# Attention with scores as three fp32r products on row halves, left-over keys with zero rows, and four buffers of probabilities

**Trace summary.** The page is one execution under the profiler, slowest core; times in us unless marked ns, Lnnn a source line. Parts: engine busy times, 40 slices in busy tenths (PEclk is TensorE's granted clock), DMA queues, the critical chain, the costliest instruction groups (busy, mean ns, idle before and its releaser), DMA issues.

```text
span 1091.4 us, 17758 instructions
## 1 busy us (share of the span) xinstructions
PE 1001.7 (92%) x6404; PEld 847.0 (78%) x6405; DVE 469.0 (43%) x988; ACT 412.6 (38%) x734; POOL 181.0 (17%) x120
## 2 busy tenths in 40 slices
PE   5999999999960598999999989999999999999996
PEld 3555555555530498999999989999999999999996
DVE  6888888888854122333333443122212212221211
ACT  4666666666650124554444442111112111111111
POOL 1111112121107003332433231010100100100101
PEclk9999999999985598999999999999999999999999
DMA  3122221224205615354554440000000001000000
GB/s 139 62 91 65 68 86 56 85 65 166 106 1 196 211 47 201 123 208 178 212 203 178 183 171 3 28 29 29 29 1 29 31 1 30 29 1 1 30 1 29
DMA packets 24711, 92.74 MB, mean 85 GB/s; under 512 B 4221, under 2 KB 12029, under 8 KB 21978
## 3 DMA queue, kind: packets, MB, share of 16 engines
q1 hardware_dynamic: 15306, 55.60, 14.7%
q0 software_dynamic: 4320, 30.45, 7.3%
q10 hardware_dynamic: 5040, 6.06, 1.6%
HBM read 76.65 MB, written 15.45 MB: 84 GB/s over the span
## 4 chain that ended last, share of the span: by engine, by line
PE 61%; issue 3%; DMA 2%; DVE 2%; POOL 1%; ACTq 1%; ACT 1%; SPq 0%; POOLq 0%; DVEq 0%
PE bank L897 16%; PE bank L898 15%; PE bank L899 15%; PE bank L1023 4%; PE bank L1025 4%; PE bank L1024 4%; POOL ordered_rows L765 1%; PE bank L958 1%; DMA rows<-ordered_rows 1%; ACTq L852 1%; DMA tile_y<-ordered_yT 1%; DMA ordered_rows<-work,pos_int 0%; ACTq L1079 0%; POOL out L1221 0%; DVE logits L679 0%
## 5 line engine op out<-in xcount | busy, mean ns | idle before, releaser
L897 PE MATMUL bank<-tile_y_hi,weights_hi 128*128 128x384 f32 x576 | 193.8, 336 | 3.1 <-DVE tile_y_lo L1144 2.8
L898 PE MATMUL bank<-tile_y_lo,weights_hi 128*128 128x384 f32 x576 | 193.8, 337 | 0.0
L899 PE MATMUL bank<-tile_y_hi,weights_lo 128*128 128x384 f32 x576 | 193.6, 336 | 0.0
L1159 DVE TENSOR_TENSOR ab<-bank,a_sb 128x384 f32<-128x384 f32 x72 | 40.1, 558 | 301.9 <-ACT a_sb L1091 301.9
L1091 ACT COPY a_sb<-bank 128x384 f32<-128x384 f32 x72 | 34.5, 480 | 317.0 <-PE bank L899 317.0
L412 ACT ACTIVATE exp<-scores,negmax_tau 128x576 f32<-128x576 f32 x144 | 103.2, 741 | 80.7 <-DVE negmax_tau L479 80.5
L1195 POOL TENSOR_TENSOR weights_lo<-weights_raw,weights_hi 128x1024 fp32r<-128x1024 f32 x36 | 86.1, 2394 | 203.7 <-ACT weights_hi L1049 188.2
L256 PE MATMUL scores<-qk 64*128 64x288 f32 (+1 forms) x640 | 101.3, 448 | 17.1 <-DVE probs L501 9.9
L479 DVE TENSOR_REDUCE negmax_tau<-scores 128x1 f32<-128x576 f32 x144 | 104.8, 755 | 27.4 <-PE scores L256 25.4
L897 PEld LDWEIGHTS bank<-tile_y_hi,weights_hi 128*128 128x128 f32 x576 | 108.1, 188 | 6.5 <-DVE tile_y_lo L1144 3.1
L898 PEld LDWEIGHTS bank<-tile_y_lo,weights_hi 128*128 128x128 f32 x576 | 108.0, 187 | 3.1
(11 more groups left out here) (149 smaller groups left out, 1668.5 us busy)
## 6 DMA issues: line engine op xcount, KB each, us to landing
weights_raw<-in_w POOLq DMA_DIRECT2D x10, 2048.0 KB, 7.9
weights_raw<-in_w SPq DMA_DIRECT2D x10, 2048.0 KB, 7.8
qk<-in_qk SPq DMA_DIRECT2D x15, 1008.0 KB, 4.9
rows<-ordered_rows SPq DMA_DIRECT2D x9, 684.0 KB
values<-in_vg SPq DMA_DIRECT2D x16, 360.0 KB, 3.0
tile_y<-ordered_yT SPq DMA_DIRECT2D x6, 768.0 KB, 5.3
ordered_yT<-y ACTq DMA_DIRECT2D x7, 540.0 KB, 5.1
ordered_yT<-y ACTq DMA_DIRECT2D x2, 684.0 KB, 4.1
```

What stands on the lines that cost most here:

```text
L897: nc.tensor.matmul(out, wh, ah, start=first, stop=False)
L898: nc.tensor.matmul(out, wh, al, start=False, stop=False)
L899: return nc.tensor.matmul(out, wl, ah, start=False, stop=last)
```

**Old kernel.**

| | before |
|---|---|
| time, median of 3 runs | 1092.14 us (1091.58 to 1094.92) |
| time of the profiled execution | 1093.15 us |
| its span | 1091.4 us |
| TensorE (PE) busy | 1001.7 us, 92% |
| VectorE (DVE) busy | 469.0 us, 43% |
| ScalarE (ACT) busy | 412.6 us, 38% |
| GpSimd (POOL) busy | 181.0 us, 17% |
| granted TensorE clock, mean | 0.968 |

**Computes.**

```python
def _attn_ref(q, k, v, tau):
    scale = 1.0 / np.sqrt(q.shape[-1])
    scores = scale * np.matmul(q, k.transpose(0, 1, 3, 2))
    thresh = np.max(scores, axis=-1, keepdims=True) - tau
    scores = np.where(scores >= thresh, scores, -1000000000.0)
    scores = scores - np.max(scores, axis=-1, keepdims=True)
    attn = np.exp(scores)
    attn = attn / (np.sum(attn, axis=-1, keepdims=True) + 1e-09)
    return np.matmul(attn, v).astype(np.float32)

def reference(...):
    attn_out = _attn_ref(...)                     # (4, 8, 576, 64)
    x = attn_out.transpose(0, 2, 1, 3).reshape(B * S, H * D)
    x = _moe_ref(x=x, ...)
    return _moe2_ref(x=x, ...)
```

**Patch.** Queries and keys arrive in a raw buffer. GpSimd scales the queries there. ScalarE copies the 2080 columns in three pieces, rounded to fp32r (`hi`), and GpSimd subtracts that from the raw values (`lo`). For the first pair VectorE does the scaling and the subtractions. A score product becomes three fp32r products (hi x hi, hi x lo, lo x hi), accumulated in PSUM. In the straddle unit, both heads' 64 queries are padded with zero columns to 128, and their six products accumulate in one bank. The left-over values get zero rows, so that their product contracts over all 128 rows. The straddle's transpose and the last head unit contract over 128 rows too. The probabilities have four buffers in place of two, one for each chunk. The addition of 1e-9 becomes a reduction over two columns.

```diff
@@ -39,9 +39,12 @@
 PAIRS = B * H // 2
 TWINS = PAIRS // 2
 HALF = S // 2
-QK = S + HALF
 CH = 4
-VG = (2 * CH + 1) * D
+Q1 = S + 2 * D
+KEYS = Q1 + CH * P
+QK = KEYS + 3 * HALF
+SPLITS = ((0, Q1), (Q1, KEYS), (KEYS, QK))
+VG = (2 * CH + 2) * D
 UW = D + E
 UNITS = 9
 SLOT = 6
...
@@ -99,28 +102,35 @@
         def sem(name):
             return ctx.enter_context(nc.semaphore(name))
-        qk = [buf(f"qk{i}", [P, 2 * QK + HALF]) for i in range(2)]
+        raw = [buf(f"raw_qk{i}", [P, QK]) for i in range(2)]
+        hi = [buf(f"qk_hi{i}", [P, QK], F32R) for i in range(2)]
+        lo = [buf(f"qk_lo{i}", [P, QK], F32R) for i in range(2)]
         vals = [buf(f"values{i}", [P, VG + 2 * UW]) for i in range(2)]
         expd = [buf(f"exp{i}", [P, S]) for i in range(2)]
-        probs = [buf(f"probs{i}", [P, 2 * S]) for i in range(2)]
+        probs = [buf(f"probs{i}", [P, 2 * S]) for i in range(CH)]
         straddle = buf("probs_straddle", [P, S])
         probsT = [buf(f"probsT_sb{i}", [P, CH, 2, S]) for i in range(2)]
         tailT = [buf(f"tailT_sb{i}", [P, S]) for i in range(2)]
         heads = buf("headsT_sb", [P, S])
         negmax = buf("negmax_tau", [P, SLOT, 2])
         thresh = buf("thresh", [P, SLOT])
-        rowsum = [buf(f"rowsum{i}", [P, UNITS]) for i in range(2)]
+        rowsum = [buf(f"rowsum_eps{i}", [P, UNITS, 2]) for i in range(2)]
         recip = buf("recip", [P, UNITS])
         tau = buf("tau_sb", [P, 1])
         ident = consts[:, C_ID:C_ID + P]
-        s_first = [sem(f"first_qk_loaded{i}") for i in range(2)]
+        s_first = [sem(f"first_qk_loaded{i}") for i in range(3)]
         s_qk = [sem(f"qk_loaded{i}") for i in range(2)]
         s_val = [sem(f"values_loaded{i}") for i in range(2)]
         s_tau = sem("tau_loaded")
         s_tau6 = sem("tau_beside_negmax")
         s_scaled1 = sem("first_q_scaled")
         s_scaled = sem("q_scaled")
+        s_hi1 = sem("first_hi_ready")
+        s_hi = sem("hi_ready")
+        s_split1 = sem("first_lo_ready")
+        s_split = sem("lo_ready")
+        s_eps = sem("eps_beside_rowsums")
         s_turn = sem("pool_turn")
         s_pturn = sem("tensor_turn")
         s_scores = sem("scores_ready")
...
@@ -162,7 +172,7 @@
         def masked(g):
             b, u, c, i = unit(g)
-            return straddle[:, :] if u == UNITS - 1 else probs[c % 2][:, i * S:(i + 1) * S]
+            return straddle[:, :] if u == UNITS - 1 else probs[c][:, i * S:(i + 1) * S]
         def score_cols(g):
...
@@ -184,10 +194,12 @@
             @block.sync
             def _(sp):
-                def load_qk(p, b):
-
-                    at_least(sp, s_scores, UNITS * (p - 1))
-                    sp.dma_start(qk[b][:, :], io["qk"][bass.ds(p, 1)].rearrange("o k c -> k (o c)")
+                def load_raw(p, b):
+
+                    if isinstance(p, int) and p == 2:
+                        sp.wait_ge(s_split1, 3)
+                    at_least(sp, s_split, 3 * (p - 2))
+                    sp.dma_start(raw[b][:, :], io["qk"][bass.ds(p, 1)].rearrange("o k c -> k (o c)")
                                  ).then_inc(s_qk[b], 16)
                 def load_values(p, b):
...
@@ -198,37 +210,42 @@
                 def twin(t):
                     if isfirst(t):
-                        sp.dma_start(qk[0][:, 0:QK], io["qk"][0, :, 0:QK]).then_inc(s_first[0], 16)
+                        sp.dma_start(raw[0][:, 0:Q1], io["qk"][0, :, 0:Q1]).then_inc(s_first[0], 16)
                         sp.dma_start(tau[:, :], io["tau"]).then_inc(s_tau, 16)
-                    load_qk(2 * t + 1, 1)
+                    load_raw(2 * t + 1, 1)
                     load_values(2 * t, 0)
                     if isend(t):
                         sp.dma_start(w_raw[:, 0:8, :], io["w"][0, :, 0:8]).then_inc(s_raw1, 16)
                     else:
-                        load_qk(2 * t + 2, 0)
+                        load_raw(2 * t + 2, 0)
                     load_values(2 * t + 1, 1)
                 run(sp, twin)
             @block.gpsimd
             def _(pool):
-                def scale(p, b):
+                def split(p, b):
                     if b == 0:
                         pool.wait_ge(s_qk[0], (p // 2) * 16)
                     else:
                         pool.wait_ge(s_qk[1], (p // 2 + 1) * 16)
-
-                    at_least(pool, s_rec, 2 * (p - 1))
                     pool.sem_inc(s_turn, 1)
-                    q = qk[b][:, 0:2 * QK].rearrange("k (i c) -> k i c", i=2)[:, :, 0:S]
-                    nc.gpsimd.tensor_scalar(q, q, SCALE, None, ALU.mult).then_inc(s_scaled, 1)
+                    nc.gpsimd.tensor_scalar(raw[b][:, 0:KEYS], raw[b][:, 0:KEYS], SCALE, None,
+                                            ALU.mult).then_inc(s_scaled, 1)
+                    for n, (c0, c1) in enumerate(SPLITS):
+
+                        if n == 0:
+                            pool.wait_ge(s_scaled, p)
+                        pool.wait_ge(s_hi, 3 * (p - 1) + n + 1)
+                        pool.sem_inc(s_turn, 1)
+                        nc.gpsimd.tensor_tensor(lo[b][:, c0:c1], raw[b][:, c0:c1], hi[b][:, c0:c1].bitcast(F32),
+                                                ALU.subtract).then_inc(s_split, 1)
                 def twin(t):
-                    if isend(t):
-
+                    split(2 * t + 1, 1)
+                    if not isend(t):
+                        split(2 * t + 2, 0)
+                    else:
                         pool.dma_start(w_raw[:, 8:16, :], io["w"][0, :, 8:16]).then_inc(s_raw2, 16)
-                    scale(2 * t + 1, 1)
-                    if not isend(t):
-                        scale(2 * t + 2, 0)
                 run(pool, twin)
             @block.tensor
...
@@ -239,22 +256,21 @@
                     if isinstance(p, int) and p == 0:
                         if u < 2:
-                            pe.wait_ge(s_scaled1, u + 1)
+                            pe.wait_ge(s_split1, u + 2)
                     elif u == 0:
-                        pe.wait_ge(s_scaled, p)
+                        pe.wait_ge(s_split, 3 * p)
                     at_least(pe, s_probs, 2 * UNITS * t + g - 1)
-                    if u == UNITS - 1:
-                        pe.sem_inc(s_pturn, 1)
-                    for i in ((i,) if u < UNITS - 1 else (0, 1)):
-                        q0 = i * QK + c * P
-                        q1 = q0 + (P if u < UNITS - 1 else D)
-                        k0 = 2 * QK if u == UNITS - 1 and i == 1 else i * QK + S
-                        out = slice(0, P) if u < UNITS - 1 else slice(i * D, (i + 1) * D)
+                    if u < UNITS - 1:
+                        parts = ((i * Q1 + c * P, KEYS + i * HALF),)
+                    else:
+                        parts = ((CH * P, KEYS), (CH * P + D, KEYS + 2 * HALF))
+                    steps = [(q0, k0, x, y) for q0, k0 in parts for x, y in ((hi, hi), (hi, lo), (lo, hi))]
+                    for n, (q0, k0, x, y) in enumerate(steps):
                         for j in range(2):
                             rows = slice(j * D, (j + 1) * D)
-                            last = nc.tensor.matmul(score_cols(g)[out, j * HALF:(j + 1) * HALF], qk[b][rows, q0:q1],
-                                                    qk[b][rows, k0:k0 + HALF], start=True, stop=True)
+                            last = nc.tensor.matmul(score_cols(g)[:, j * HALF:(j + 1) * HALF], x[b][rows, q0:q0 + P],
+                                                    y[b][rows, k0:k0 + HALF], start=(n == 0), stop=(n == len(steps) - 1))
                     last.then_inc(s_scores, 1)
                 def transpose(t, g):
...
@@ -272,7 +288,7 @@
                         at_least(pe, s_norm, 4 * (p - 1))
                         at_least(pe, s_evt, 2 * p if b == 1 else 2 * p - 1)
-                    nc.tensor.transpose(extra_ps[:, c * P:(c + 1) * P], probs[c % 2][:, CH * P:CH * P + P],
+                    nc.tensor.transpose(extra_ps[:, c * P:(c + 1) * P], probs[c][:, CH * P:CH * P + P],
                                         ident).then_inc(s_tt, 1)
                 def straddle_tail(p, b):
...
@@ -283,9 +299,8 @@
                         at_least(pe, s_hev, 2 * p)
                     pe.sem_inc(s_pturn, 1)
                     for i in range(2):
-                        rows = slice(i * D, (i + 1) * D)
-                        last = nc.tensor.matmul(straddle_bank(p, b)[rows, 0:D], straddle[rows, CH * P:S],
-                                                consts[rows, C_ID + i * D:C_ID + (i + 1) * D], start=True, stop=True)
+                        last = nc.tensor.matmul(straddle_bank(p, b)[i * D:(i + 1) * D, 0:D], straddle[:, CH * P:S],
+                                                consts[:, C_ID + i * D:C_ID + (i + 1) * D], start=True, stop=True)
                     last.then_inc(s_tt, 1)
                 def product(p, b, n):
...
@@ -308,14 +323,10 @@
                             pe.wait_ge(s_hev, 2 * p + 1)
```

(88 more changed lines are left out.)

**Effect.** Faster: a run takes 0.82% less time than it did.

| | before | after |
|---|---|---|
| time, median of 7 runs each | 1091.72 us (1090.48 to 1098.9) | 1083.13 us (1082.1 to 1087.45) |
| ratio, 95% interval | | 0.9918 (0.9896 to 0.9941) |
| span of the profiled execution | 1091.4 us | 1080.4 us |
| first score product starts | 6.26 us | 9.21 us |
| first operation behind attention (the sum of the gate's logits) | 318.24 us | 311.67 us |

The kernel is 8.6 us faster, less than half of the 19 us that was forecast. The last row of the table is the measure for all that follows: it marks the end of the stage that the change touches. There the two profiled executions differ by 6.6 us.

A forecast was written before the change was run, and what follows sets the result against it. TensorE was taken to bound attention. Cheaper scores would save 25 to 29 us, late exponentials leave 20 to 23 us of that, and the start lose 2.5 us: 1073 us predicted, range 1056 to 1094.

The forecast's parts named there:

- The term of the scores: Attention, scores of two units: six slots, 0.83 us at most instead of 1.17; over 72 steps 25 to 29 us less.
- TensorE sets the pace: Attention stage, to about 300 us: TensorE, busy 98.03 of 100 us, limits it; VectorE 83.68, ScalarE 65.38.
- 3.8 to 3.85 us instead of 3.75: Attention step length: ScalarE's added copies make some exponentials late, leaving 20 to 23 us won.
- cost nothing that I can read: Zero rows in attention's left-over values: no cost, as a product's shape changes, not its columns.
- a short wait of VectorE: Attention: four buffers of probabilities take this wait away; no size given.
- The start: Before the first score product: copies and differences come ahead of it, 2.5 us lost.
- The strongest rival: Attention scores: row halves do not overlap, twelve slots take 1.5 to 1.7 us, kernel about 1120 us; slower overall 0.15.

**Why the prediction was wrong.**

The direction was right, and the size was not: 19 us forecast, 8.6 us measured. The main cause of the measured gain is not the fp32r products, on which the forecast rested. It is the two smaller parts, the zero rows (left-over values padded so that their products use all 128 rows) and the four buffers of probabilities. The kernel before with only these two, and fp32 scores as ever, measured 1083.6 us (7.2 us less than the kernel before beside it, ratio 0.9934), the whole change 1083.13 us (8.6 us less, ratio 0.9918). In attention, which ended at 318.24 us before, the zero rows alone brought the end to 315.81 us, the four buffers alone to 314.69 us, both to 312.82 us, and the whole change to 311.67 us. That as much as 8.6 us came out is luck, as seen from the forecast: the part that it relied on, the fp32r scores with the copies and the later start that they need, is worth 1.15 us at the end of attention, and 5.4 us came from two parts that it had put at nothing or left without a price.

- **The term of the scores, "0.35 to 0.4 us less a step". This is the step that failed.** The forecast gave the scores of two units "six slots, 0.83 us at most" in place of 1.17 us, in all 72 steps. Six pairs of fp32r products take 0.13 us each, with both row halves side by side, as was assumed. But the first pair holds the array 0.24 us, and the transposes follow 0.22 us after the start of the last pair: 0.99 us, a gain of 0.18 us at best. Where the scores start behind a wait for VectorE's mask, it was 1.33 us against 1.42 to 1.43 us, a gain of 0.09 to 0.10. Over nine steps (one turn of the attention loop, a twin) the groups of scores took 11.13 us with fp32r against 11.73 us with fp32 and both smaller parts: 0.60 us less, where the forecast comes to 3.2 to 3.6. The loop became 0.45 us shorter by it. What the 0.24 us of a first pair consists of stays open: it also shows where a unit starts behind a wait with no change of tiling ahead of it.
- **The unit of both heads' last 64 queries (the straddle), which the sum left out.** It was treated like any other unit. Before, its four small products ran in the four quarters of the array, and the group with it took 1.33 to 1.34 us. Now it has six pairs, and the group takes 1.39 us, or 1.67 us where it stands second. With three of the six pairs left out attention ended 3.2 us earlier.
- **"TensorE sets the pace", by its busy share.** This was read from 98.03 busy microseconds in 100. It holds for some steps only. With two of every three fp32r score products left out, TensorE was spared 5.2 us a twin (40 pairs of 0.13 us) and the loop became 2.36 us shorter; its products' idle time before VectorE's mask grew from 3.3 to 14.4 us between 100 and 280 us. The scores have two banks of PSUM, and the second unit of a step cannot start before VectorE's second mask, 0.74 us behind the first. The section Performance Expectations of Trainium Kernel Development and Optimization, in the Trainium skill, calls matmul busy time a bad metric for the distance to the limit because matmuls are pipelined. The traces agree: 98.03 us before and 98.25 us of 100 after, with other work in them.
- **ScalarE, for whose late exponentials the forecast took "3.8 to 3.85 us instead of 3.75" a step.** Wrong. With its copies and GpSimd's differences cut to two columns attention ended at 311.55 instead of 311.67 us, and no step of the steady loop moved by more than 0.04 us. A likely reason, read from the program and not tested, is that the copies' results are wanted some steps later, so that a full step can pass work on.
- **The zero rows: "cost nothing that I can read".** They gave 2.4 us. It was read from the columns, and columns were not what a left-over product cost: a 128x64 product after a 128x64 one starts 0.10 us sooner (0.53 us against 0.63) than a 64x64 one does.
- **The four buffers: "a short wait of VectorE".** It was named and not priced, and was the largest single part, 3.6 us alone. Once in nine steps the mask waited 0.46 us for a transposition that stands behind the longest piece of TensorE's work, TensorE then waited 0.23 us for the mask, and the step took 4.07 us where it takes 3.57 us without.
- **The start: 2.5 us lost.** It was 2.95 us (9.21 instead of 6.26 us).
- **The strongest rival, no overlap of fp32r products on row halves.** It did not occur, with pairs 0.13 us apart.

Taken together for attention: the two smaller parts 5.4 us, the fp32r products 4.0 us from the first score on, the later start -2.9 us beside the kernel with both smaller parts, 6.6 us in all. Of the 8.6 us between the medians, 2 us are not assigned: what lies behind attention took 45.7 to 48.3 us in one stretch of unchanged code, from one execution to another.

**What to carry to other kernels.**

Before a faster form of a product is priced by its columns, read from the timeline what the first and the last product of its group cost, and how many such groups there are; here the edges took half of the expected gain in the best step (0.18 us left of 0.35 to 0.4). A wait that closes a circle between two engines (mask waits for transposition, scores wait for mask) can lengthen the step by all that it lasts, here 0.50 us where VectorE waited 0.46, and a further buffer can open it. Ask for each step, not for the stage, which engine is waited for: leaving 5.2 us of work a twin out of the engine that is 98% busy made the loop 2.36 us shorter, 45% of it.

**What was not expected of the hardware.**

- Two fp32r products of 288 columns on the two row halves started together every 0.13 us, the rate at which single 128x128 products of 270 columns followed one another (0.13 us). The overlap is complete inside a group; the first pair and the step from the last pair to the transposes take longer, 0.24 and 0.22 us.
- At the start of the kernel the same pairs were 0.24 us apart (9.38, 9.62, 9.86 us), while the profile shows a granted clock of 1.00 for the first 20 us. Eight fp32 transposes at 14.90 us took 1.97 us there, and 1.10 us later, at 18.68 us. A product costs about double in the first 18 us here. What sets it was not tested.
